# W_out's products of a max-out layer as three one-pass products of split operands, and the last 64 keys with 64 rows

**Profiler page.** The page is one execution under the profiler, slowest core; times in us unless marked ns, Lnnn a source line. Parts: engine busy times, 40 slices in busy tenths (PEclk is TensorE's granted clock), DMA queues, the critical chain, the costliest instruction groups (busy, mean ns, idle before and its releaser), DMA issues.

```text
span 939.3 us, 17673 instructions
## 1 busy us (share of the span) xinstructions
PE 893.5 (95%) x5132; PEld 690.4 (74%) x5133; DVE 719.3 (77%) x2191; ACT 566.0 (60%) x1274; POOL 618.3 (66%) x592
## 2 busy tenths in 40 slices
PE   5698989999999999999999999999999999999997
PEld 2354958668685777759686786858686898998996
DVE  6999999999999999999999999999803721251211
ACT  3776778678777787778786787766532321332221
POOL 7989888877877798868888778774552421231221
PEclk9799999999999999999999999999999999999999
DMA  8612112321212212121211221111052161116110
GB/s 268 209 46 60 48 47 68 97 83 46 70 47 58 67 49 69 44 72 57 58 57 46 82 59 56 48 37 37 16 157 93 46 225 42 48 36 233 45 56 33
DMA packets 69270, 70.84 MB, mean 75 GB/s; under 512 B 15456, under 2 KB 50560, under 8 KB 69184
## 3 DMA queue, kind: packets, MB, share of 16 engines
q1 hardware_dynamic: 65264, 59.44, 20.9%
q0 software_dynamic: 3920, 10.40, 3.5%
HBM read 59.05 MB, written 10.76 MB: 74 GB/s over the span
## 4 chain that ended last, share of the span: by engine, by line
PE 82%; issue 6%; DVE 5%; ACT 4%; POOL 3%; DMA 0%; SPq 0%; DVEq 0%; POOLq 0%; ACTq 0%
PE m_ps L1443 19%; PE m_ps L1525 11%; PE m_ps L1469 9%; PE o_ps L1416 8%; PE s_ps L1508 8%; PE t_ps L1400 6%; PE m_ps L1457 6%; PE s_ps L1383 4%; PE o_ps L1508 3%; PE s_ps L1378 3%; DVE top L1171 2%; PE t_ps L1378 2%; PE m_ps L1476 2%; PE m_ps L1462 1%; PE t_ps L1497 1%
## 5 line engine op out<-in xcount | busy, mean ns | idle before, releaser
L823 POOL TENSOR_TENSOR scores<-scores,below 128x576 f32<-128x576 f32 x144 | 182.6, 1283 | 90.0 <-ACT below L961 89.6
L1443 PE MATMUL m_ps<-xT,w_sb 128*128 128x192 f32 x1152 | 200.6, 328 | 1.6 <-ACT xT L1003 1.6
L1443 PEld LDWEIGHTS m_ps<-xT,w_sb 128*128 128x128 f32 x1152 | 185.5, 190 | 5.6 <-issue 3.6
L1171 DVE MAX8 top<-upper 128x8 f32<-128x288 f32 x384 | 159.3, 448 | 0.3 <-issue 0.3
L996 ACT COPY probsT<-t_ps 128x384 f32<-128x384 f32 x240 | 106.6, 492 | 38.3 <-PE t_ps L1400 38.3
L1173 DVE MATCH_REPLACE8 upper<-top,upper 128x288 f32<-128x288 f32 x288 | 125.4, 443 | 0.2 <-issue 0.2
L831 POOL TENSOR_SCALAR probs<-probs,inverse 128x576 f32<-128x576 f32 x144 | 105.1, 748 | 30.9 <-DVE inverse L1161 30.7
L1400 PEld LDWEIGHTS t_ps<-ident,probs 128*128 128x128 f32 x720 | 86.1, 141 | 44.8 <-issue 20.7
L1400 PE MATMUL t_ps<-ident,probs 128*128 128x128 f32 x720 | 103.6, 275 | 13.0 <-ACT probsT L996 11.8
L969 ACT ACTIVATE probs<-scores,shift 128x576 f32<-128x576 f32 x144 | 111.9, 784 | 2.3 <-POOL scores L823 1.8
L961 ACT ACTIVATE below<-scores,steep_kth 128x576 bf16<-128x576 f32 x144 | 109.4, 777 | 2.2
(11 more groups left out here) (208 smaller groups left out, 1749.9 us busy)
## 6 DMA issues: line engine op xcount, KB each, us to landing
k_sb<-keys_t SPq DMA_DIRECT2D x48, 288.0 KB, 2.6
v_sb<-values SPq DMA_DIRECT2D x48, 256.0 KB, 2.7
raw<-e_w SPq DMA_DIRECT2D x12, 1024.0 KB, 5.3
maxout_rows<-x_rows SPq DMA_DIRECT2D x18, 256.0 KB, 2.2
q_sb<-queries_t SPq DMA_DIRECT2D x48, 64.0 KB, 2.5
w_sb<-w SPq DMA_DIRECT2D x2, 1536.0 KB, 8.5
q_rest<-queries_t SPq DMA_DIRECT2D x96, 16.0 KB, 2.3
v_sb<-values SPq DMA_DIRECT2D x48, 32.0 KB, 2.6
```

The source lines that it names most:

```text
L823: nc.gpsimd.tensor_tensor(scores[:, r % RING, i, :], scores[:, r % RING, i, :], below[:, i, :], ALU.subtract).then_inc(masked_ready, 1)
L1171: nc.vector.max(best, src).then_inc(topk_step, 1)
L1443: ins = nc.tensor.matmul(dst[:, a * BLK:(a + 1) * BLK], w_sb[:, w, c, (first + a) * P:(first + a + 1) * P], xT[:, m % 2, c, b % SPAN * BLK ...
```

**Timings so far.**

- median of 3 runs: 941.09 us
- the profiled execution: 940.93 us
- its span: 939.3 us
- PE busy: 893.5 us (95%), weight loads 690.4 us
- DVE (VectorE) busy: 719.3 us (77%)
- ACT (ScalarE) busy: 566.0 us (60%)
- POOL (GpSimd) busy: 618.3 us (66%)
- PE in the chain that ended last: 82%

**Task.**

```python
# attention: batch 4, heads 8, 576 tokens, head_dim 64
scores = scale * np.matmul(q, k.transpose(0, 1, 3, 2))
kth = np.partition(scores, -top_k, axis=-1)[..., -top_k:-top_k + 1]     # top_k = 32
attn = softmax(np.where(scores >= kth, scores, -1e9))
x = np.matmul(attn, v)                      # rows (2304, 512) after the heads are joined
# max-out: w1, w2, w3 (512, 768), w_out (768, 512)
h = np.maximum(np.maximum(x @ w1, x @ w2), x @ w3)
x = (h @ w_out).astype(np.float32)
# experts: 8, w1 (512, 1024), w2 (1024, 512); each token goes to the one of its largest logit
h = np.maximum(x[mask] @ w1[e], 0.0)
out[mask] = gate_w[mask, None] * (h @ w2[e])
```

**Change tried.** The w_out of the max-out is split into a high part `wo_h` (type float32r, copied by ACT in three pieces in rounds 3, 4 and 5) and a low part `wo_l` (what the copy left, subtracted by POOL in rounds 6, 7 and 8). Each unit is split in the same way: the sum of the ways is now rectified twice, once in float32 and once into `unit_h`, and the difference goes to `unit_l` (on POOL, after its `divide`; for the last three units on DVE). Each product of `hT` and `wo_sb` becomes three products: high by high, high by low, low by high. A buffer of ways is now free when the low part is made, not when the ways are added. The last key block is turned with 64 columns and multiplied with 64 rows, and the zeros behind it are no longer written. The buffers are laid out anew. The diff is cut to its core.

```diff
+def keys_in(c):
+
+    return P if c < FULL else KREST
 # buffers: hT (2 spans) is gone; new are
+        wo_h = sb("wo_h", [P, FB, D], F32R)
+        unit_h = sb("unit_h", [P, FB, SW], F32R)
+        unit_l = sb("unit_l", [P, FB, SW], F32R)
+            wo_l = hb("wo_l", [P, FB, D], F32R)
...
+        def wait_for_unit(eng, n):
+
+            early_units = SUPERS * UNITS - len(LAST_UNITS)
+            wait_apart(eng, passed, hidden_ready, min(n + 1, early_units))
+            if n >= early_units:
+                wait_apart(eng, passed, late_hidden_ready, n + 1 - early_units)
...
 # POOL
             def add_ways(m, u):
...
                 pool.wait_ge(moe_copied, PLACE[m, ("A", u, 1)] + 1)
-                both = [ways[:, n % UNIT_BUFS, w, :].rearrange("p (a n) -> p a n", a=2) for w in range(WAYS)]
-                nc.gpsimd.tensor_tensor(hT[:, m % 2, first:first + 2, half * BLK:(half + 1) * BLK], both[0], both[1],
-                                        ALU.add).then_inc(ways_added, 1)
+                nc.gpsimd.tensor_tensor(way(m, u, 0), way(m, u, 0), way(m, u, 1), ALU.add).then_inc(ways_added, 1)
+
+            def low_unit(m, u):
+
+                pool.wait_ge(hidden_high, m * UNITS + u + 1)
+                nc.gpsimd.tensor_tensor(unit_part(unit_l, u), way_pair(m, u, 1), unit_part(unit_h, u).bitcast(F32),
+                                        ALU.subtract).then_inc(hidden_ready, 1)
+
+            def low_out(n):
+
+                pool.wait_ge(out_high, n + 1)
+                nc.gpsimd.tensor_tensor(out_piece(wo_l, n), out_piece(wo_sb, n), out_piece(wo_h, n).bitcast(F32),
+                                        ALU.subtract).then_inc(out_low, 1)
...
                 if in_range(r - 1):
                     divide(r - 1)
+                if r in SPLIT_AT:
+                    low_out(SPLIT_AT.index(r))
+                for m, u in finished_units(r - 1):
+                    low_unit(m, u)
...
 # ACT
             def rectify(m, u):
...
-                part = hT[:, m % 2, first:first + 2, half * BLK:(half + 1) * BLK]
-                nc.scalar.activation(part, part, ACT.Relu).then_inc(hidden_ready, 1)
+                act.wait_ge(ways_added, m * UNITS + u + 1)
+                nc.scalar.activation(way(m, u, 1), way(m, u, 0), ACT.Relu)
+                nc.scalar.activation(unit_part(unit_h, u), way_pair(m, u, 0), ACT.Relu).then_inc(hidden_high, 1)
+
+            def high_out(n):
+
+                act.wait_ge(w3o_in_sem, 16 * 2)
+                nc.scalar.copy(out_piece(wo_h, n), out_piece(wo_sb, n)).then_inc(out_high, 1)
...
-                        act.wait_ge(ways_added, n + 1 - UNIT_BUFS)
+                        wait_for_unit(act, n - UNIT_BUFS)
...
 # PE
-                                              probs[:, r % PROB_BUFS, i, c * P:(c + 1) * P], ident[:, :])
+                ins = nc.tensor.transpose(d_ps[0:keys_in(c), c % 2, at:at + P],
+                                              probs[:, r % PROB_BUFS, i, c * P:c * P + keys_in(c)], ident[:, :])
...
-                                               v_sb[:, slot, c, h * HEAD:(h + 1) * HEAD], probsT[:, h, c, :],
+                                               v_sb[0:keys_in(c), slot, c, h * HEAD:(h + 1) * HEAD],
+                                               probsT[0:keys_in(c), h, c, :],
...
+            def hidden_out(dst, i, j):
+
+                for n, (h, w) in enumerate(((unit_h, wo_h), (unit_h, wo_l), (unit_l, wo_h))):
+                    ins = nc.tensor.matmul(dst[:, :], h[:, j, i * P:(i + 1) * P], w[:, j, :],
+                                           start=False, stop=(j == FB - 1 and n == 2))
+                return ins
...
                     if i == 1:
-                        pe.wait_ge(hidden_ready, m * UNITS + HALF_UNITS + 1)
+                        wait_for_unit(pe, m * UNITS + HALF_UNITS)
                     for j in range(Y_PARTS[i]):
-                        nc.tensor.matmul(dst[:, :], hT[:, m % 2, j, i * P:(i + 1) * P], wo_sb[:, j, :],
-                                         start=False, stop=False)
+                        hidden_out(dst, i, j)
...
-                    pe.wait_ge(hidden_ready, m * UNITS + (HALF_UNITS if i == 0 else UNITS))
+                    wait_for_unit(pe, m * UNITS + (HALF_UNITS if i == 0 else UNITS) - 1)
+                    if m == 0 and i == 0:
+                        wait_apart(pe, passed, out_low, PIECES_OF_OUT)
                     for j in range(Y_PARTS[i], FB):
-                        ins = nc.tensor.matmul(dst[:, :], hT[:, m % 2, j, i * P:(i + 1) * P], wo_sb[:, j, :],
-                                               start=False, stop=(j == FB - 1))
+                        ins = hidden_out(dst, i, j)
```

More of the change, by code:

```diff
@@ L76 @@
 UNIT_BUFS = 3
+SPLIT_AT = (6, 7, 8)
+HIGH_AT = (3, 4, 5)
 HALF_UNITS = FB // 2
 UNITS = SPAN * HALF_UNITS
+PIECES_OF_OUT = 3
 XT = SW // P
@@ L273, in __init__ @@
         self.mod_is = sb("mod_is", [P, 2, T])
-        self.lg = sb("lg", [P, T, E])
-        self.tmp = sb("tmp", [P, T, E])
         self.best = sb("best", [P, T])
@@ L477, in program @@
         rows_i = sb("rows_i", [1, NC1], I32)
[L480 to L484, removed]
+        wo_h = sb("wo_h", [P, FB, D], F32R)
+        wg_sb = sb("wg_sb", [P, DK, E])
+        with ExitStack() as loaded:
+            lb = lambda name, shape: loaded.enter_context(nc.sbuf_tensor(name, shape, F32))
+            w3_sb = lb("w3_sb", [P, DK, FF])
+            w3t_sb = lb("w3t_sb", [P, FB, D])
+            wo_sb = lb("wo_sb", [P, FB, D])
+        unit_h = sb("unit_h", [P, FB, SW], F32R)
+        ways = sb("ways", [P, UNIT_BUFS, WAYS, SW])
+        unit_l = sb("unit_l", [P, FB, SW], F32R)
         x2 = sb("x2_rows", [P, XT, D])
         x2T = sb("x2T", [P, DK, P])
-        wo_sb = sb("wo_sb", [P, FB, D])
-        wg_sb = sb("wg_sb", [P, DK, E])
+        shared.lg = sb("lg", [P, T, E])
+        shared.tmp = sb("tmp", [P, T, E])
         with ExitStack() as held:
@@ L514, in program @@
             below = hb("below", [P, GROUP, SEQ], BF16)
-            probs = hb("probs", [P, PROB_BUFS, GROUP, KB * P])
+            probs = hb("probs", [P, PROB_BUFS, GROUP, SEQ])
             sums = hb("sums", [P, 2, GROUP, 2])
@@ L525, in program @@
         hTl = sb("hTl", [P, FB2, CH], F32R)
+        hTh = sb("hTh", [P, FB2, CH], F32R)
+        y_sb = sb("y_sb", [P, SUBS, D])
         raw = sb("raw", [P, PIECES, PIECE])
@@ L535, in program @@
         xTl = sb("xTl", [P, DK, CH], F32R)
-        hTh = sb("hTh", [P, FB2, CH], F32R)
-        y_sb = sb("y_sb", [P, SUBS, D])
         pb = lambda name, shape: ctx.enter_context(nc.psum_tensor(name, shape, F32))
@@ L567, in program @@
         sum_pads_ready = sem("sum_pads_ready")
-        v_pads_ready = sem("v_pads_ready")
         scores_ready = sem("scores_ready")
@@ L592, in program @@
         ways_added = sem("ways_added")
+        hidden_high = sem("hidden_high")
         hidden_ready = sem("hidden_ready")
+        late_hidden_ready = sem("late_hidden_ready")
+        out_high = sem("out_high")
+        out_low = sem("out_low")
         x2_stored = [sem(f"x2_stored{i}") for i in range(XT)]
@@ L629, in used_expert, with out_piece, unit_part, way @@
                     eng.value_load(act_i[0:1, 2, bass.ds(a, 1)], min_val=1, max_val=NCH - 1))
+        def wait_for_unit(eng, n):
[3 more added lines that the diff above has]
+                wait_apart(eng, passed, late_hidden_ready, n + 1 - early_units)
+        def out_piece(w, n):
+            size = FB // PIECES_OF_OUT
+            return w[:, n * size:(n + 1) * size, :]
+        def unit_part(hidden, u):
+            half, first = u // HALF_UNITS, u % HALF_UNITS * 2
+            return hidden[:, first:first + 2, half * BLK:(half + 1) * BLK]
+        def way(m, u, w):
+            return ways[:, (m * UNITS + u) % UNIT_BUFS, w, :]
+        def way_pair(m, u, w):
+            return way(m, u, w).rearrange("p (a n) -> p a n", a=2)
         def best_eight(r, i, chunk):
@@ L690, in _ @@
                 load_v(r)
-            load_weights(w3t_sb, w3T, w3o_in_sem)
+            load_weights(w3t_sb[:, :, :], w3T, w3o_in_sem)
             sp.dma_start(shared.bias[:, :, :], bias.rearrange("(a m) e -> a m e", a=1).broadcast_to([P, 2, E]))\
@@ L722, in _ @@
                 elif r == 1:
-                    load_weights(w3_sb, w_in[WAYS], w3_in_sem)
+                    load_weights(w3_sb[:, :, :], w_in[WAYS], w3_in_sem)
                     load_weights(wg_sb[:, :, :], w_gate, w3_in_sem)
@@ L786, in _ @@
                                     base=0, pattern=[[-1, P]], channel_multiplier=1).then_inc(ident_ready, 1)
-            nc.gpsimd.memset(probs[:, :, :, SEQ:KB * P], 0.0).then_inc(pads_ready, 1)
             nc.gpsimd.memset(logits[:, :, :], 0.0).then_inc(pads_ready, 1)
-            pool.wait_ge(pads_ready, 2)
-            nc.gpsimd.memset(v_sb[KREST:P, :, FULL, :], 0.0).then_inc(v_pads_ready, 1)
-            pool.wait_ge(v_pads_ready, 1)
```

(34 more changed lines are left out.)

**Outcome.** New time over old: 1.0113, so slower.

The changed kernel takes 951.76 us, the median of 4 runs (951.24 to 951.95), beside 941.07 us before (4 runs). The ratio is 1.0113, 95% interval 1.0098 to 1.0128: it is 10.7 us slower.

A forecast was written before the change was run, and what follows sets the result against it. The prediction took DVE, with 2.6 us of rest in 94, as the bound before 672 us and PE after it. 941.1 - 2.9 (last span) - 2.5 (before 672 us) + 1.0 (added work) = 936.7 us, range 931 to 941.5.

The forecast's parts named there:

- Three one-pass products take 0.16 us less than one float32 product: W_out products on PE: 0.70 us against 0.86; 17 us over 108 products, 2.9 us of it in the last span.
- The subtractions mostly fit into POOL's idle time: Between units and their W_out products: added work mostly fits, since POOL idles 17 us of 94; delay costs 1.0 us.
- the prediction's list of added work: On ACT and POOL: 36 more ACT passes at 0.51 us, 18 us; 36 subtractions, 33 on POOL at about 1.0 us.
- The load of the subtractions themselves: 36 subtractions, 33 on POOL: mostly fit into its idle 17 us of 94; only 1.0 us taken for added work's delay.
- The 64-row form counts as nothing: Last keys' 64-row and 64-column forms on PE: counted as nothing, because the moving side keeps its width.
- DVE is the floor before 672 us: Attention phase: DVE busy 91.3 to 91.6 of 94 us, rest 2.6; of PE's 14 us saved there, 2.5 count.
- The way to the other side: Exponentials delayed, DVE's wait 9 to some 20 us, PE stands about 1 us per span; near 946 us; slower 0.12.

**Why the prediction was wrong.**

The prediction said 936.7 us (931 to 941.5) and gave slower 0.12; the kernel took 951.8. The main cause of the loss is that PE, which executes its items in their order, stands at the W_out products until POOL has made the low part of a unit (a unit is 256 hidden columns by 192 tokens of the max-out's result). The two engines meet 11 times (19.4 us of standing in the profile, a wait that the kernel before did not have). With PE waiting only for the unit's high part, which ScalarE makes, and as many products, passes and subtractions as before (low unit by high weights left out, high unit by low weights in its place), the kernel took 935.26 us instead of 951.76: the waits for units cost 16.5 us, more than the whole loss of 10.7. One wait for POOL, 3.5 us for the low part of W_out, is still in that kernel.

Step by step:

- *Three one-pass products take 0.16 us less than one float32 product.* Right. In the last span, from 674 us on, 18 products were to save 2.9 us; with the wait gone they take 4.37 + 8.38 us instead of 5.35 + 10.32, which is 2.9 us.

- *The subtractions mostly fit into POOL's idle time, and what they put between a unit and its products costs 1.0 us.* This is the step that failed. It compared busy shares (POOL idle for 17 us of 94) where what counted was when each subtraction ends. Before, PE could go on when ScalarE had rectified a unit, and that had little to spare: PE stood once, 1.2 us, at its first group, began 0.8 us after the last rectification at the second group of each of the first five spans, and 1.1 to 1.3 us after it at the first group of each later span. Of the kernel before, ScalarE's rectifications and PE's group that waits for them (start us, us):

```profile
239.34 0.92 ACT L1011 ACTIVATE stage<-stage 128x384 f32<-128x384 f32 x2
241.57 0.70 PE L1469 MATMUL m_ps<-wo_sb,stage 128*128 128x512 f32 x1
```

  Now a second pass of 0.51 us for each unit and then 1.0 us of POOL for each, 2.0 us where two units are finished together, follow behind POOL's division of probabilities before PE may begin. That is longer than the room there was. The same place in the changed kernel, where PE is free from 248.98 us:

```profile
247.77 0.51 ACT L1059 ACTIVATE unit_h<-ways 128x384 fp32r<-128x384 f32 x1
248.21 1.95 POOL L892 TENSOR_TENSOR unit_l<-ways,unit_h 128x384 fp32r<-128x384 f32 x2
250.31 0.47 PE L1479 MATMUL m_ps<-wo_h,unit_h 128*128 128x512 f32 x1 [1.33 <-POOL unit_l L892]
```

  Ten of the eleven waits are 1.2 to 2.1 us. The worst is the first, 5.5 us, since POOL also splits W_out there, in three passes of 2.36 us that the prediction's list of added work leaves out; without them the first wait was 2.5 us and the kernel took 947.92 us, 3.8 us less.

- *A pause can have a second price.* During the first pause the granted clock fell to 0.50, 1.2 GHz, and stayed there from 136 to 142 us, and the 18 one-pass products took 6.09 us; without subtractions the same group took 4.43 us at full clock. After the last pause, of 1.7 us, such a group took 5.97 us, against 4.37 us where PE waits for the high part alone. Behind the nine other pauses, of 1.2 to 2.1 us, the groups took no longer than without them (4.42 us for 18), so the length of a pause alone doesn't tell. Only the price of the last pause, 1.6 us, is within the 16.5: the kernel that waits for high parts still stood at its first group, for W_out, and took 5.98 us there. The Trainium skill, "TensorE: Matmul & The Clock Gate", section "What's actually happening", says that the share of clock pulses is set by how busy PE has been recently; the trace agrees in that the clock fell in or right behind a pause.

- *The load of the subtractions themselves.* It was counted as nothing, as fitting into idle time. Where PE reads high parts only, leaving out the subtractions took the time from 1003.74 to 997.73 us (both with 8 chunks of experts instead of 6), so it costs 6.0 us, the later release of the buffers of ways included, some 5 us of it in the first 250 us of the span.

- *The 64-row form counts as nothing, since the moving side keeps its width.* Wrong in size: the reason holds for the products, not for the weight loads. With the values of the last key block weighed with 128 rows again, the changed kernel took 946.19 us, 5.6 us less; with PE's wait for POOL gone too, it was 930.79 against 935.26, 4.5 us less. The products keep their length, and the switch of rows makes the next weight load stand for 0.28 us, 0.14 us of the group's 1.92. The Trainium skill, "TensorEngine Tiling (Array Packing)", section "Key Properties", says that changing the tiling mode drains TensorE; the trace agrees with a cost at the switch. The Trainium skill, "TensorE: Matmul & The Clock Gate", section "Why this matters for your kernels", says that a single product of 32 rows takes the time of one of 128; the trace agrees for 64 rows (348 ns against 334).

- *DVE is the floor before 672 us, so of PE's 14 us there only 2.5 count.* Mis-sized. DVE's rest was 2.6 us of each 94 us, and the prediction took it once for the whole phase; over the 520 us between PE's steps 10 and 48 (from 143.6 us on in the kernel before) it comes to some 14 us (an estimate, 520 / 94 x 2.6). With PE waiting for high parts and the last key block weighed with 128 rows, these rounds took 509.8 us instead of 520.4, 10.6 us less, DVE's busy share rose from 97.2% to 98.6% (between 150 and 636 us), and its wait for the exponentials there, 6.7 us before, was gone. So DVE had room for most of what PE saved, and has little left at the new pace. That the predicted 936.7 us is near the 935.26 us of the kernel without waits for units is luck: the sum has too little of both, of the gain in these rounds and of the costs of the 64-row form and the load, and what is missing about cancels.

- *The way to the other side.* It was named with its time, 946 us: DVE's wait for the exponentials was to grow from 9 to 20 us, and it did, to 20.2 us, and PE was to stand 1 us at each span's first product. But DVE's wait was for the most part a consequence: it fell to 9.4 us when PE read high parts only and no longer waited, and to 10.8 us where PE waited for high parts but still used W_out's low part, although POOL and ScalarE did all they had done. The load has a smaller part in it: without the subtractions it fell from 9.4 to 4.4 us. PE stood at two groups of a span, not one.

In sum, where PE begins to weigh the last values (683.0 us in the kernel before, called round 50 here), against the kernel before: without waits and without subtractions 7.1 us earlier; the load of the subtractions 5.9 us; the waits 16.0 us, with that for W_out's low part; together 14.8 us later. A span of eight rounds adds up in the same way, as an estimate: waits of 1.3 and 1.2 us, 8 x 0.14 = 1.1 us for the 64-row form, less 18 x 0.16 = 2.9 us saved, 0.7 us; most spans lost 0.8 to 0.9 us. What comes after gives back 4.0 us: 1.9 us by the last twelve W_out products, and about 2 us in the experts, where the change has no work. There 24 products take 5.46 us in the chain instead of 5.59. The buffers lie elsewhere in SBUF; whether that is the reason was not tried.

**What to carry to other kernels.**

When work is put between a producer and an engine that works in order, ask when the last link ends and when the consumer comes to it, not how idle the engine that does the work is on average; here an engine that is free for 18% of the time delivered 1 to 2 us late ten times, and 5.5 us late once. A rest in one window of a phase comes again in every other window of it: multiply before you take it for a bound. Split operands so that what comes late is used late: put other products between, or the products of the high part first (no run here tried such an order; the run that showed the cause leaves the late operand out). A smaller form of a product isn't cheaper by its size: measure what the switch between forms costs.

**What the runs showed of the hardware.**

- A weight load for 64 rows, behind loads for 128 rows, began after 0.28 us in which PE loaded nothing, and the group of 20 products took 1.92 us instead of 1.78; the 64-row products were 348 ns each, the 128-row ones 334.
- In a pause of PE of 5.5 us the granted clock fell to 0.50 and stayed there for about 6 us, 3.4 us of them behind the pause; one-pass products of 512 columns took 0.63 us in the records instead of 0.39. Behind nine pauses of 1.2 to 2.1 us in the same kernel the groups took no longer than without a pause; behind one of 1.7 us the group took 5.97 us instead of 4.37.
- One-pass products of 512 columns of the experts took 5.46 us for 24 in the changed kernel and 5.59 before, with the same code and shapes; the cause was not looked for.
